# Attention with alternating heads, fp32 probabilities and one head in each half of TensorE's columns

**Profile.** How to read it: one execution, slowest core, us unless ns; L and a number is a source line. 1 busy time by engine, 2 the same in 40 slices (tenths; PEclk the granted TensorE clock), 3 DMA queues, 4 the chain that set the end, 5 groups by cost and what they waited for, 6 DMA issues and landing times.

```text
span 1618.5 us, 18131 instructions
## 1 busy us (share of the span) xinstructions
PE 1586.4 (98%) x7409; PEld 1326.2 (82%) x7409; DVE 513.7 (32%) x916; ACT 506.6 (31%) x862; POOL 438.8 (27%) x239
## 2 busy tenths in 40 slices
PE   7899999899999999999999999999999999999999
PEld 6788888788888878888888888888888888888887
DVE  6899998311111123212121121111121121212111
ACT  5678877544444321111121121121121112112110
POOL 7756754444444500220130040031022013004000
PEclk8999999999999999999999999999999999999999
DMA  3112120323323200120020020021011002001000
GB/s 130 69 50 74 50 77 1 129 99 93 102 92 104 91 27 1 40 65 1 13 92 0 0 82 23 1 65 39 1 50 55 0 27 79 0 1 52 26 27 27
DMA packets 25282, 79.16 MB, mean 49 GB/s; under 512 B 2928, under 2 KB 5104, under 8 KB 25200
## 3 DMA queue, kind: packets, MB, share of 16 engines
q1 hardware_dynamic: 25200, 78.00, 14.8%
HBM read 74.85 MB, written 3.15 MB: 48 GB/s over the span
## 4 chain that ended last, share of the span: by engine, by line
PE 81%; DVE 0%; ACT 0%; DMA 0%; issue 0%; DVEq 0%
PE wide_ps L617 13%; PE wide_ps L619 13%; PE wide_ps L618 13%; PE ps L842 11%; PE ps L844 11%; PE ps L843 11%; PE ps L771 3%; PE ps L772 3%; PE ps L773 3%; DMA staged<-slices 0%; DVE out_sb L1044 0%; PE wide_ps L808 0%; PE wide_ps L807 0%; PE wide_ps L830 0%; ACT L960 0%; ACT w_hi_late L892 0%
## 5 line engine op out<-in xcount | busy, mean ns | idle before, releaser
L920 ACT ACTIVATE g_hi<-wide_ps 128x512 fp32r<-128x512 f32 x192 | 114.8, 598 | 870.8 <-PE wide_ps L619 870.8
L1017 DVE SCALAR_TENSOR_TENSOR g_lo<-wide_ps,g_hi 128x512 fp32r<-128x512 f32 x192 | 132.8, 692 | 778.4 <-ACT g_hi L920 778.4
L730 POOL TENSOR_TENSOR w_lo_early<-staged,w_hi_early 128x1024 fp32r<-128x1024 f32 x52 | 124.5, 2394 | 772.4 <-ACT w_hi_early L892 772.4
L617 PE MATMUL wide_ps<-x_hi,w_hi_early 128*128 128x512 f32 x480 | 187.7, 391 | 4.0 <-DVE g_lo L995 3.6
L619 PE MATMUL wide_ps<-x_hi,w_lo_early 128*128 128x512 f32 x480 | 187.3, 390 | 0.0
L618 PE MATMUL wide_ps<-x_lo,w_hi_early 128*128 128x512 f32 x480 | 187.2, 390 | 0.0
L617 PE MATMUL wide_ps<-x_hi,w_hi_late 128*128 128x512 f32 x480 | 186.8, 389 | 0.0
L619 PE MATMUL wide_ps<-x_hi,w_lo_late 128*128 128x512 f32 x480 | 186.7, 389 | 0.0
L618 PE MATMUL wide_ps<-x_lo,w_hi_late 128*128 128x512 f32 x480 | 186.7, 389 | 0.0
L730 POOL TENSOR_TENSOR w_lo_late<-staged,w_hi_late 128x1024 fp32r<-128x1024 f32 x56 | 133.8, 2397 | 162.8 <-ACT w_hi_late L892 162.8
L842 PE MATMUL ps<-w_hi_late,g_hi 128*128 128x512 f32 x384 | 149.9, 390 | 0.0
(11 more groups left out here) (128 smaller groups left out, 2472.5 us busy)
## 6 DMA issues: line engine op xcount, KB each, us to landing
staged<-slices SPq DMA_DIRECT2D x108, 512.0 KB, 3.6
q_raw<-q_t SPq DMA_DIRECT2D x16, 384.0 KB, 3.1
k_raw<-k_t SPq DMA_DIRECT2D x16, 384.0 KB, 3.7
v_raw<-v_p SPq DMA_DIRECT2D x16, 192.0 KB, 4.0
out<-out_sb SPq DMA_DIRECT2D x12, 256.0 KB, 2.1
w_raw<-slices SPq DMA_DIRECT2D x4, 512.0 KB, 7.0
gate_raw<-w_gate SPq DMA_DIRECT2D x1, 256.0 KB, 6.8
p_raw<-proj_rows SPq DMA_DIRECT2D x1, 128.0 KB, 3.5
```

The source lines that it names most:

```text
L617: pe.matmul(dst, w_hi[:, cols], shared.x_hi[:, c, xs], start=(c == 0), stop=False)
L730: pool.tensor_tensor(w_lo[u % 8], staged[:, u % 4, :], as_f32(w_hi[u % 8]), ALU.subtract)\
L920: act.activation(g_hi[:, j % 4, :], hid[j % 2][:, :], ACT.Relu).then_inc(expert_hi, 1)
L1017: dve.scalar_tensor_tensor(out=g_lo[:, j % 4, :], in0=hid[j % 2][:, :], scalar=0.0, in1=as_f32(g_hi[:, j % 4, :]), op0=ALU.max, op1=ALU.su ...
```

**Timings so far.**

| | before |
|---|---|
| time, median of 3 | 1617.67 us (1615.36 to 1619.49) |
| profiled execution, its time and its span | 1620.36 us, 1618.5 us |
| granted TensorE clock, mean | 0.991 |
| TensorE busy | 1586.4 us, 98% |
| VectorE, ScalarE, GpSimd busy | 513.7, 506.6, 438.8 us |

**Computes.**

```python
# q, k, v: (2, 8, 768, 64) fp32; proj: (64, 6)
q_bits = (einsum('bhsd,dk->bhsk', q, proj) > 0)
k_bits = (einsum('bhsd,dk->bhsk', k, proj) > 0)
mask = bucket(q_bits)[:, :, :, None] == bucket(k_bits)[:, :, None, :]
scores = np.where(mask, scale * np.matmul(q, k.transpose(0, 1, 3, 2)), -1e9)
attn = np.exp(scores - scores.max(-1, keepdims=True))
attn = attn / (attn.sum(-1, keepdims=True) + 1e-9)
x = np.matmul(attn, v)              # (2, 8, 768, 64) -> (1536, 512)
x = _moe_ref(x)                     # dense layer, mish
return _moe2_ref(x)                 # eight experts with routing
```

**Patch.** The steps of the two heads of a pair alternate, so that a chunk is three query tiles of both heads (six steps). The turned probabilities are kept as they are, fp32: ScalarE moves one bank, VectorE the other. The values are not split either. They are summed by fp32 matmuls with 64 columns of weights each, one head writing partitions 0 to 63 of the PSUM bank and the other 64 to 127. The reciprocals are done per chunk, go through the other output bank and are moved to SBUF by ScalarE; the product is taken from PSUM. One of GpSimd's three copies of the queries becomes a DMA inside SBUF. The loop over steps is written out without its periodic form, with the same order of instructions per step otherwise.

```diff
-        v_st = sb("v_st", [P, 4, QT, 2 * D], F32R)
+        v_sb = sb("v_sb", [P, 4, QT, D])
-        pt_hi = sb("pt_hi", [P, 2, QT, HS], F32R)
-        pt_lo = sb("pt_lo", [P, 2, QT, HS], F32R)
-        o_half = sb("o_half", [P, HS])
-        o_sum = sb("o_sum", [P, S])
+        p_turned = sb("p_turned", [P, 2, 2, QT, HS])
+        inv_sb = sb("inv_sb", [P, HS])
...
 # sync
+                sp.wait_ge(head_parts, 4 * h + 1)
+                sp.dma_start(as_f32(q_mask[0:D, h % 4, :]), as_f32(q_st[0:D, h % 4, :])).then_inc(q_copied[h % 4], 16)
...
 # tensor
-            def scores(m, at):
-                head, t = divmod(m, QT)
+            def scores(m):
+                pair, t, side = place(m)
...
             def turn
-                    if item + half >= 2:
-                        pe.wait_ge(turns_used, at(item + half - 1, 48))
+                    if n >= 1:
+                        pe.wait_ge(moved, n)
...
             def values
                 for kt in (2 * part, 2 * part + 1):
-                    for src in (pt_hi, pt_lo):
-                        last = pe.matmul(out_ps[c % 2][:, 0:HS], v_st[:, head % 4, kt, :], src[:, c % 2, kt, :],
-                                         start=(kt == 0 and src is pt_hi), stop=(kt == QT - 1 and src is pt_lo))
+                    for side in range(2):
+                        last = pe.matmul(out_ps[c % 2][D * side:D * side + D, 0:HS],
+                                         v_sb[:, (2 * pair + side) % 4, kt, :], p_turned[:, c % 2, side, kt, :],
+                                         start=(kt == 0), stop=(kt == QT - 1))
...
             def step
-                if n >= 4:
-                    values(n, at)
+                if w >= 1 and i in (1, 3, 5):
+                    values(w - 1, i // 2)
...
 # after the last step
             hidden_tile(pe, shared, shared.hid[0], 0, 0)
-            values(STEPS + 1, static)
-            values(STEPS + 2, static)
-            values(STEPS + 3, static)
+            values(CHUNKS - 1, 0)
+            values(CHUNKS - 1, 1)
+            values(CHUNKS - 1, 2)
...
 # vector
-            def turned_low(n, at):
...
-                for half in range(2):
-                    dve.tensor_tensor(pt_lo[:, (n // 3) % 2, kts, cols],
-                                      turn_ps[half][:, 0:HS].rearrange("p (t q) -> p t q", t=3),
-                                      as_f32(pt_hi[:, (n // 3) % 2, kts, cols]), ALU.subtract)\
-                       .then_inc(turns_used, 1)
+            def move_right(n):
+                c, t, side = n // CS, (n % CS) // 2, n % 2
+                dve.wait_ge(turns_ready, 2 * n + 2)
...
+                dve.tensor_copy(p_turned[:, c % 2, side, 3:6, t * P:(t + 1) * P],
+                                turn_ps[1][:, 0:HS].rearrange("p (t q) -> p t q", t=3)).then_inc(right_moved, 1)
...
-                dve.tensor_tensor(o_sum[rows, cols], out_ps[c % 2][rows, 0:HS], o_half[rows, :], ALU.add)\
-                   .then_inc(sum_ready, 1)
...
+            def step(n):
                 if n + 2 < STEPS:
+                    clamp(n + 2)
+                if w >= 2 and i == 0:
+                    normalise(w - 2)
+                move_right(n)
+                if w >= 1 and i == 1:
+                    invert(w - 1)
...
 # scalar
-                for half in range(2):
-                    act.activation(pt_hi[:, c % 2, 3 * half:3 * half + 3, cols],
-                                   turn_ps[half][:, 0:HS].rearrange("p (t q) -> p t q", t=3), ACT.Copy)\
-                       .then_inc(pt_hi_ready, 1)
+                act.activation(p_turned[:, c % 2, side, 0:3, t * P:(t + 1) * P],
+                               turn_ps[0][:, 0:HS].rearrange("p (t q) -> p t q", t=3), ACT.Copy)\
+                   .then_inc(left_moved, 1)
```

More of the change, by code:

```diff
@@ L57, in attention @@
     PAIRS = BH // 2
[L58 removed]
+    CHUNKS = BH
     PS = 2 * QT
+    CS = QT
     SCALE = float(D) ** -0.5
[L61 to L62 removed]
     assert S == 768 and BH == 16 and PS == 12
@@ L132, in attention, with place @@
         slice_highs = sem("slice_highs")
+        def place(n):
+            pair, s = divmod(n, PS)
+            return pair, s // 2, s % 2
         def score_item(n):
@@ L143, in bits_item, with pair_scored @@
             return side if pair == 0 else 4 + 14 * (pair - 1) + (7, 9)[side]
[L146 to L157, removed]
+        def pair_scored(pair):
+            return score_item(PS * pair + PS - 1) + 1
         block = ctx.enter_context(nc.Block())
@@ L168, in _ @@
             sp.dma_start(k_raw[:, 1, :], k_t[1, :, :]).then_inc(first_loaded[3], 16)
-            for h in range(2):
-                sp.dma_start(v_raw[:, h, :, :].rearrange("p t d -> p (t d)"), v_p[h, :, :])\
-                  .then_inc(first_loaded[4 + h], 16)
             sp.wait_ge(first_lows, 4)
-            sp.wait_ge(head_parts, 10)
+            sp.wait_ge(head_parts, 8)
             for h in range(2, 4):
[L176 to L190, removed]
+                load_qk(h, [heads_loaded[h % 2]] * 2)
+            for h in range(4):
+                load_v(h)
+            for h in range(2, BH):
+                sp.wait_ge(head_parts, 4 * h + 1)
+                sp.dma_start(as_f32(q_mask[0:D, h % 4, :]), as_f32(q_st[0:D, h % 4, :])).then_inc(q_copied[h % 4], 16)
+                if h + 2 < BH:
+                    sp.wait_ge(head_parts, 4 * h + 4)
+                    load_qk(h + 2, [heads_loaded[h % 2]] * 2)
+                if h % 2 == 1 and h >= 5:
+                    sp.wait_ge(out_ready, h - 3)
+                    load_v(h - 1)
+                    load_v(h)
+            sp.wait_ge(head_parts, 4 * BH)
             for u in range(4):
@@ L210, in _, with split @@
                 .then_inc(proj_ready, 1)
-            def split_qk(h, at, first):
+            def split(h):
                 slot, raw = h % 4, h % 2
[L217 to L221, removed]
+                pool.wait_ge(heads_loaded[raw], 32 * (h // 2))
+                if h >= 4:
+                    pool.wait_ge(items_used, pair_scored(h // 2 - 2))
@@ L235, in split_v @@
[L235 to L252, removed]
+                pool.wait_ge(head_parts, 4 * h + 4)
+            def x_low(pair):
+                pool.wait_ge(x_hi_ready, pair + 1)
+                pool.tensor_tensor(x_slice(x_lo, pair), o_norm[:, :], as_f32(x_slice(x_hi, pair)),
@@ L253, in x_low @@
                                    ALU.subtract).then_inc(x_lo_ready, 1)
             pool.wait_ge(proj_ready, 7)
[L256 to L279, removed]
+            for pair in range(1, PAIRS):
+                if pair >= 3:
+                    x_low(pair - 3)
+                split(2 * pair)
+                split(2 * pair + 1)
+            x_low(PAIRS - 3)
             for u in range(4):
@@ L285, in _ @@
                     .then_inc(shared.slice_lo, 1)
-            x_low(PAIRS - 2, lambda v, per: v)
+            x_low(PAIRS - 2)
         @block.tensor
         def _(pe):
-            def scores(m, at):
-                head, t = divmod(m, QT)
-                slot, item = head % 4, score_item(m)
+            def scores(m):
+                pair, t, side = place(m)
+                slot, item = (2 * pair + side) % 4, score_item(m)
                 if t == 0:
[L294 to L297, removed]
+                    h = 2 * pair + side
+                    pe.wait_ge(head_parts, 4 * h + 4)
+                    if h >= 2:
+                        pe.wait_ge(q_copied[h % 4], 16 * ((h - 2) // 4 + 1))
+                    pe.wait_ge(q_masked, h + 1)
+                    pe.wait_ge(k_masked, h + 1)
+                pe.wait_ge(items_used, item - 1)
                 q_cols = slice(t * P, (t + 1) * P)
@@ L304, in scores, with bits @@
                 last.then_inc(items_ready, 1)
-            def bits(pair, side, at):
+            def bits(pair, side):
                 item = bits_item(pair, side)
@@ L311, in bits @@
                 else:
-                    pe.wait_ge(head_parts, at(5 * (2 * pair + 1) + 5, 20))
+                    pe.wait_ge(head_parts, 4 * (2 * pair + 1) + 4)
                 if item >= 2:
-                    pe.wait_ge(items_used, at(item - 1, 28))
+                    pe.wait_ge(items_used, item - 1)
                 for c in range(2):
@@ L338, in turn, with values @@
                     last.then_inc(turns_ready, 1)
-            def values(n, at):
-                c, part = (n - 1) // 3 - 1, (n - 1) % 3
-                head = c // 2
+            def values(c, part):
+                pair = c // 2
                 if part == 0:
-                    pe.wait_ge(turns_used, at(turn_item(3 * c + 2) + 2, 48))
-                    pe.wait_ge(v_parts, at(2 * head + 2, 8))
-                    if c >= 2:
-                        pe.wait_ge(sum_ready, at(c - 1, 8))
-                    if c >= 5 and c % 4 in (1, 2):
-                        pe.wait_ge(normed, at(2 * ((c - 5) // 4) + c % 4, 4))
```

(200 more changed lines are left out.)

95 lines of the change are left out of this document (45 added, 50 removed).

**Effect.** Change in run time: -0.62%.

| | before | after |
|---|---|---|
| time, median (runs) | 1618.35 us (4) | 1608.66 us (4) |
| ratio | | 0.9938, 95% interval 0.9924 to 0.9952 |
| profiled execution, its time and its span | 1620.36 us, 1618.5 us | 1606.63 us, 1604.8 us |
| granted TensorE clock, mean | 0.991 | 0.994 |
| busy: TensorE, VectorE | 1586.4, 513.7 us | 1582.7, 461.4 us |

The kernel is 9.7 us faster by the medians, 0.62% by the ratio. The forecast was 1593 us, 25 us faster: the direction is right, and the forecast gain is over twice the measured one. The two profiled executions are 13.7 us apart, since the one of the kernel before was slower than its four timed runs and the one after the fastest of its four; what follows from their traces is larger than the medians show by up to 4 us.

A forecast was written before the change was run, and what follows sets the result against it. The prediction took VectorE to pace attention before (2.79 us a step) and TensorE after (2.52 us with overlap and stalls). 96 steps save 26 us, the last chunk gives back 2 us: 1593 us, range 1583 to 1650.

The forecast's parts named there:

- VectorE sets the pace; the change relieves it: Attention stage: VectorE, busy 36.98 of 40 us, sets 2.79 us a step; the change lowers it to about 2.05 us.
- main fork: Values matmuls in attention: two column halves overlap, 0.64 us a step and 1593 us, or not, 1.28 us and 1647 us.
- that side of the fork: No overlap of column halves: 3.05 us a step, 96 steps cost 25 us more, 1647 us; slower given 0.34.
- TensorE's floor: TensorE's work per attention step with overlap: about 2.40 us, 2.52 with stalls, so 96 steps save 26 us.
- about 1.75 us: All TensorE work in an attention step other than the values matmuls, per step.
- saving 0.06 us a step: Values on TensorE per attention step: four matmuls before, 0.70 us; two overlapping fp32 matmuls after, 0.64 us.
- The term for the last chunk: End of attention: the last chunk, summed after the loop, gives back 2 us of the saving.
- GpSimd's load as a mere relief: Attention stage: GpSimd loses its splits of the values; no size given.
- the one that sets the pace after the change: Attention stage: TensorE paces once VectorE falls to about 2.05 and ScalarE to about 1.95 us a step.
- 0.12 us a step that it added for stalls: Attention step on TensorE: stalls raise the step with overlap from about 2.40 to 2.52 us.

**Why the prediction had the direction right and the size wrong.**

**The main cause.** The gain comes from VectorE's subtraction of the low parts. VectorE paced the attention (36.98 us busy in 40), and TensorE waited 15.5 us for it over the stage; after the change it was 29.93 us and the waits 6.1 us. Taking both of a step's subtractions out of the old kernel, with TensorE's matmuls as they were, made it 22.8 us faster (1594.85 us). Its mean clock between 60 and 100 us was then 1.00, where it had been 0.96. Moving ScalarE's copy to VectorE as well, so that it has two instructions of 0.55 us a step again, cost the new kernel 5.8 us of its 9.7 us (1614.49 us). That step of the prediction, "VectorE sets the pace; the change relieves it", held, and the direction was right for the reason given. Not separated is how much of the 22.8 us is VectorE's time and how much the shorter way from the transposes to a free bank.

**The halves overlap.** The prediction made this its main fork: 0.64 us of values a step if the two halves of the columns run together, 1.28 us if not, and then 1647 us. They do: with both heads in one half the kernel took 1659.14 us, 50.5 us more than the new kernel and 12 us above the 1647 us of that side of the fork. The page "TensorE: Matmul & The Clock Gate" of the Trainium skill, part 3, "Packing small matmuls — row/col tiling", says that several matmuls can run in different tiles of the array at the same time; this case agrees, with 0.168 us an instruction in two halves against 0.32 us in one. The section "The mechanism" of that part of the Trainium skill says that matmuls start and end strictly in program order. With the four matmuls of a group ordered head by head, the group still took 1.45 us and its starts came in pairs 13 ns apart; in program order the second head's could not have started before the first head's fourth instruction, about 1 us into the group. Here the measurement decides.

**The step that failed: TensorE's floor.** The prediction put TensorE's work in a step, with overlap, at 2.40 us: 0.64 us of values and "about 1.75 us" for the rest, and 2.52 us with stalls, so that 96 steps would save 26 us. The new kernel's timeline gives 0.79 us for the values and 1.83 us for the rest, 2.62 us together, and between 100 and 220 us a step took 2.67 us (45 steps in 120 us), where the old kernel's took 2.79. TensorE had 0.17 us of room below VectorE's old pace and not 0.39 us.

- The values. In ordinary steps without waits, two steps took 4.30 us in the new kernel and 4.10 us in the old one without its subtraction. A group of eight is four rounds of two; only the middle ones are 0.32 us apart. The first takes 0.37 us, the last 0.42 us until the transposes start, 1.44 us in all where four times 0.32 were counted. Another 0.09 us goes ahead of the group and 0.05 us is lost in the transposes behind it. Instead of saving 0.06 us a step the fp32 values cost 0.10 us more, about 9 us over the 45 groups of the loop.
- The rest. A step without values takes 1.36 us. Once in a pair come the reciprocals (two times 0.67 us) and the projections that give the query and key bits (eight matmuls each, 1.4 and 2.95 us), 0.47 us a step. The prediction gave its 1.75 us without the parts, and 0.174 us was the only distance it named for an fp32r matmul of 384 columns. The key bits of the kernel before already showed twice that, where a weight of 64 rows alternates with one of 128:

```profile
145.66 0.42 PE L325 MATMUL wide_ps<-k_hi,pk_st 128*128 128x384 f32 x1
146.01 0.43 PE L325 MATMUL wide_ps<-k_mask,pk_st 64*128 64x384 f32 x1
146.37 0.44 PE L325 MATMUL wide_ps<-k_hi,pk_st 128*128 128x384 f32 x1
146.74 0.44 PE L325 MATMUL wide_ps<-k_mask,pk_st 64*128 64x384 f32 x1
```

  Eight of them are 0.37 us apart, 1.6 us more in each pair, 0.13 us a step.

The term for the last chunk was right: its values took 4.02 us where they had taken 2.08, the 2 us that the prediction gave back.

**The step that was not there: what GpSimd holds up.** The prediction counted GpSimd's load as a mere relief. In the new kernel GpSimd's splits of the next stage's weights fell beside VectorE's last key masks, which took 4.86 us in place of 1.16; TensorE stood still for 3.3 us. In the old kernel GpSimd was let go 8.7 us after the masks had started, in the new one 1.9 us before; the reason is that ScalarE converts a finished pair's result in step 7 of the next pair and no longer in step 10. The shorter attention is not the cause: without its subtractions the old kernel had a shorter one still, and its last masks took 1.16 us. Holding the splits back until the masks were written took the new kernel from 1608.66 to 1602.19 us; of these 6.5 us some 4 us can be seen in the trace where the hold-up was, and the ratios to the old kernel give 4.9 us. The page "SBUF — State Buffer", section "Terms", of the Trainium skill says that VectorE and GpSimd contend for one pair of ports with an exclusive lock in which the loser blocks fully. The trace agrees for the masks, which stay within SBUF (4.86 us beside GpSimd, 1.16 us without); the clamp, which reads PSUM, kept its 0.95 us.

**The sum.** 22.8 us from the subtractions, less about 9 us for the fp32 values, less 4 to 6.5 us for the hold-up, leaves 7 to 10 us; measured are 9.7 us. The 22.8 and the hold-up are differences between timed kernels, the 9 us is an estimate from timelines. The order of the heads, the lighter GpSimd and the longer tail are mixed in what is left and were not taken apart. One hold-up also went the other way: in the traces the masks made for the second pair of heads took 3.08 us in the old kernel, beside GpSimd, and TensorE waited 2.25 us, while in the new kernel they took 1.16 us.

**The clock.** Leaving out a third of the value matmuls took 24 us of TensorE's work away and brought nothing (1611.02 us against 1608.66, with overlapping intervals): TensorE's waits for VectorE grew from 6.1 to 25.6 us, and its mean granted clock between 60 and 260 us fell from 0.99 to 0.94. The prediction spoke of TensorE as the one that sets the pace after the change. That is too simple: ordinary steps run without a wait, but VectorE's steps with reciprocals and masks lie right behind, hidden by the value groups. The 0.12 us a step that it added for stalls compare with 0.06 us of listed waits (6.1 us over 96 steps).

**What to carry to other kernels.**

Before counting on a relieved engine, work out the next engine's floor from the distances between its instructions, shape by shape, add what comes once in a while, and compare two whole steps without waits; TensorE's busy share, 98% before and 99% after, did not show the floor here. Two fp32 matmuls of 64 columns in the two halves of the array cost somewhat more than four fp32r ones of 128 columns (0.79 and 0.69 us a step), so the form is worth choosing for what it takes from the other engines, not for TensorE. When an instruction moves to another step, look at whom it releases: here it let GpSimd start beside VectorE's SBUF instructions, and one wait put that right.

**What was not expected of the hardware.**

- Order within a group of eight instructions does not matter for the overlap of halves: groups ordered head by head took 1.45 us, alternating ones 1.44 us, while the whole kernel with one half took 1659.14 us against 1608.66 us.
- A TensorE wait can cost twice. With a third of the value matmuls left out, transposes soon after a wait of 2.23 us took 1.48 us in place of 0.82, at the lower of the two clock levels (1.2 in place of 2.4 GHz). Not every wait does it: with the heads ordered one after the other the longest wait was 3.3 us as well, and the clock stayed at 1.00 between 220 and 260 us, where the new kernel's was 0.96.
- Matmuls of 384 columns whose weights have 64 and 128 rows in turn start 0.37 us apart, with 128 rows throughout 0.174 us.
- Small VectorE instructions within SBUF are stretched beside GpSimd: the spread of reciprocals from 0.36 to 1.47 us, a key mask from about 0.6 to 2.7 us, while the clamp and the copy of the turned probabilities, which read PSUM, kept their 0.95 and 0.55 us.
